# A routed expert stage whose loop is turned by one tile: the second down tile of a block opens the next iteration

## The chip, the cores and the metric

The kernel runs on one core of a Trainium2 chip. The metric is device time in microseconds (us), the median of several executions. Engines: TensorE (PE, with its weight load PEld) multiplies; VectorE (DVE), ScalarE (ACT) and GpSimd (POOL) work element by element; SyncE (SP) and, here, ACT and POOL issue DMAs. Each engine follows its own instruction stream and meets the others at semaphores.

## The reference

Three layers follow one another. Attention with hash buckets gives 1536 rows of 512 numbers; a mixture of experts sends each row to one of 8 experts; a feed-forward layer of width 2048 ends it.

```python
def _moe_ref(x, modality_id, w_gate, modality_bias, w1, w2):
    logits = x @ w_gate + modality_bias[modality_id]
    e_idx = np.argmax(logits, axis=1)
    ...
    for e in range(E):
        mask = e_idx == e
        ...
        h = np.maximum(x[mask] @ w1[e], 0.0)
        out[mask] = gate_w[mask, None] * (h @ w2[e])

def _moe2_ref(x, w_in, w_out, alpha):
    h = x @ w_in
    g = np.maximum(h, 0.0) + alpha * np.minimum(h, 0.0)
    return (g @ w_out).astype(np.float32)
```

## The kernel before

Every matrix product is made of three: an operand is split into a high part (ACT copies it, rounded) and a low part (DVE subtracts the high part), and hi*hi, lo*hi and hi*lo are added in one bank of PSUM.

The expert layer works on blocks of 256 rows ("slots") of one expert, sorted by expert; a block has two tiles of 128 rows. The number of blocks is only known on the chip (`n_blocks`, 7 here), so each engine runs a loop whose count it reads from a table. PE's turn through block i is, in `block(i)`:

1. up: 96 matmuls of 256 columns (L893 to L895) from the block's rows `xt` and `w1` into banks 0 to 3. ACT makes `ht_hi` of each bank (L1128), DVE `ht_lo` (L1533).
2. `turn_rows(i + 1)`: 8 transposes (L875) of the next block's rows, which POOL has gathered (L636).
3. down, `down_tile(0)`: 24 matmuls of 512 columns (L915, L917, L919) into bank 6. It waits for `ht_lo` pair by pair.
4. `down_tile(1)`: the same into bank 7, unless the block's second tile holds no rows. That bit is read from `half_table` (L924), and where it is set one matmul of zeros (L931) stands in for the tile. Here that is so for the fourth block alone.

ACT copies each down tile to `y_sb` and issues its store to DRAM (L1139, L1141). Where the next block belongs to another expert (the bit `switch`, set once here), ACT and DVE then split the new `w2`.

The last layer takes 3 groups of 512 rows. POOL gathers a group's rows (`x2g`, L695) and scales them by the gate (L701). `turn_tiles` on PE transposes them, 16 transposes (L948) into banks 0 to 3 for the first group; ACT and DVE split them into `x2_hi` and `x2_lo` (L1161, L1565). Then chunk after chunk of the width goes through `up` (L964 to L966), an activation (DVE L1576, L1579), the split of its result (`g_hi` L1169, `g_lo` L1584) and `down` (L974 to L976). Between the first transposes and the first `up` PE runs 9 matmuls of zeros, `keep_warm(WARM[2], 5)` (L823), whose result nobody reads. The chunks' weights are split as they come (`wi_hi` L1149, `wi_lo` L1554).

The order is the order in which the code is written, engine by engine; there is no scheduler.

Of the kernel before, what the change touches and what calls it, by code (L numbers as in the profile page):

```python
# [35 lines left out]
ACT = mybir.ActivationFunctionType  # L36
AX = mybir.AxisListType

P = 128
# [10 lines left out]
E, F = 8, 1024  # L50
FC = F // P
F2 = 2048
FC2 = F2 // P
BLOCK = 256
BT = BLOCK // P
# [7 lines left out]
WARM = (8, 12, 9, 3, 10, 3)  # L63
# [18 lines left out]
TB_NU, TB_E, TB_NB, TB_U = 0, 1, 1 + E, 2 + E  # L82
N_FIRST = TB_NB
TB_SW = TB_U + NBMAX + 2
# [35 lines left out]
def build(nc, q, k, v, proj, mod_id, w_gate, mod_bias, w1, w2, w_in, w_out, alpha, consts, out):  # L120
    ctx = ExitStack()
    with ctx:
        sem = lambda name: ctx.enter_context(nc.semaphore(name))

        def sb(stack, name, shape, dt):
            return stack.enter_context(nc.sbuf_tensor(name, shape, dt))
# [3 lines left out]
        y_dram = nc.dram_tensor("y_slots", [NBMAX * BLOCK, D], F32).ap()  # L130
        bank = ctx.enter_context(nc.psum_tensor("bank", [P, 8, 512], F32))
# [6 lines left out]
        table = sb(ctx, "table", [P, N_TABLE], I32)  # L138
# [84 lines left out]
        w2_hi, w2_lo = m("w2_hi", [P, FC, D], F32R), m("w2_lo", [P, FC, D], F32R)  # L223
        xg = m("xg", [P, BT, D])
        xt_hi, xt_lo = m("xt_hi", [P, KD, BLOCK], F32R), m("xt_lo", [P, KD, BLOCK], F32R)
        ht_hi, ht_lo = m("ht_hi", [P, FC, BLOCK], F32R), m("ht_lo", [P, FC, BLOCK], F32R)
        y_sb = m("y_sb", [P, BT, D])
# [67 lines left out]
        w1_ready, w2_ready = [sem("w1_rd0"), sem("w1_rd1")], [sem("w2_rd0"), sem("w2_rd1")]  # L295
        idx_set, rows_in = sem("idx_set"), [sem(f"rows_in{tt}") for tt in range(BT)]
        bx_made, bx_hi, bx_lo = sem("bx_made"), sem("bx_hi"), sem("bx_lo")
        h_made, h_hi, h_lo = sem("h_made"), sem("h_hi"), sem("h_lo")
        y_made, y_out, y_stored = sem("y_made"), sem("y_out"), sem("y_stored")
# [9 lines left out]
        block = ctx.enter_context(nc.Block())  # L309
# [399 lines left out]
        def _(pe):  # L709
# [110 lines left out]
            def keep_warm(count, b):  # L820

                for _ in range(count):
                    pe.matmul(bank[:, b, :], zeros_b[:, 0:P], zeros_b[:], start=True, stop=True)  # L823
# [30 lines left out]
            for s in range(1, TT):  # L854
                mm = pe.matmul(rank_ps[:, s * E:TT * E], ones_b[:], hot[:, 0:(TT - s) * E],
                               start=False, stop=True, skip_group_check=True)
# [3 lines left out]
            for c in range(TT):  # L860
                mm = pe.matmul(idx_ps, row_hot_b[:, c, :], tile_id_b[:, c].rearrange("p a s -> p (a s)"),
                               start=(c == 0), stop=(c == TT - 1))
# [19 lines left out]
            n_blocks = pe.value_load(table[0:1, TB_NB:TB_NB + 1], min_val=1, max_val=NBMAX)  # L882
            def block(i):
                u = pe.value_load(table[0:1, bass.ds(i + TB_U, 1)], min_val=0, max_val=E)
                pe.wait_ge(bx_lo, BT * (i + 1))
                for fp in range(FC // 2):
                    if fp % 2 == 0:
                        pe.wait_ge(w1_ready[fp // 2], u + 1)
                    for fc in (2 * fp, 2 * fp + 1):
                        dst = bank[:, fp, (fc % 2) * BLOCK:(fc % 2) * BLOCK + BLOCK]  # L890
                        fs = slice(fc * P, fc * P + P)
                        for kc in range(KD):
                            pe.matmul(dst, w1_hi[:, kc, fs], xt_hi[:, kc, :], start=(kc == 0), stop=False)  # L893
                            pe.matmul(dst, w1_hi[:, kc, fs], xt_lo[:, kc, :], start=False, stop=False)  # L894
                            mm = pe.matmul(dst, w1_lo[:, kc, fs], xt_hi[:, kc, :], start=False,  # L895
                                           stop=(kc == KD - 1))
                    mm.then_inc(h_made, 1)
                if isinstance(i, int):
                    pe.wait_ge(hot_made, PARTS)
                    pe.wait_ge(crow_made, 1)  # L900
                    for c in range(TT):
                        mm = pe.matmul(sort_ps, crow_hot[:, c, :], part_id[:, c].rearrange("p a s -> p (a s)"),
                                       start=(c == 0), stop=(c == TT - 1))
                    mm.then_inc(sort_made, 1)
                turn_rows(i + 1)

                def down_tile(tt):
                    ts = slice(tt * P, tt * P + P)
                    pe.wait_ge(y_out, BT * i + 1)
                    for fc in range(FC):  # L910
                        if tt == 0 and fc % 4 == 0:
                            pe.wait_ge(w2_ready[fc // 4], u + 1)
                        if tt == 0 and fc % 2 == 0:
                            pe.wait_ge(h_lo, 4 * i + fc // 2 + 1)
                        pe.matmul(bank[:, 6 + tt, :], ht_hi[:, fc, ts], w2_hi[:, fc, :],  # L915
                                  start=(fc == 0), stop=False)
                        pe.matmul(bank[:, 6 + tt, :], ht_hi[:, fc, ts], w2_lo[:, fc, :],  # L917
                                  start=False, stop=False)
                        mm = pe.matmul(bank[:, 6 + tt, :], ht_lo[:, fc, ts], w2_hi[:, fc, :],  # L919
                                       start=False, stop=(fc == FC - 1))  # L920
                    mm.then_inc(y_made, 1)

                pe.wait_ge(half_ready, 1)
                half = pe.value_load(half_table[0:1, bass.ds(i, 1)], min_val=0, max_val=1)  # L924
                down_tile(0)
                pe.wait_ge(sort_read, 1)
                with pe.If(half < 1):
                    down_tile(1)
                with pe.If(half > 0):
                    pe.wait_ge(y_out, BT * i + 1)  # L930
                    pe.matmul(bank[:, 7, :], zeros_b[:, 0:P], zeros_b[:], start=True, stop=True  # L931
                              ).then_inc(y_made, 1)

            block(0)
            with pe.Fori(1, n_blocks) as i:
                block(i)


# [40 lines left out]
                mm.then_inc(down_made, 1)  # L979

            turn_tiles(0, range(GT))
            keep_warm(WARM[2], 5)
            for grp in range(GROUPS):
                c0 = grp * FC2
                if grp:
# [23 lines left out]
        def _(act):  # L1009
# [91 lines left out]
            def split_w2(u):  # L1101
                for hf in range(2):
                    cs = slice(hf * 4, hf * 4 + 4)
                    act.wait_ge(w2_in[hf], 16 * (u + 1))
                    act.activation(w2_hi[:, cs], w2_raw[:, cs], ACT.Copy).then_inc(w2_hi_done[hf], 1)
# [10 lines left out]
            n_blocks = act.value_load(table[0:1, TB_NB:TB_NB + 1], min_val=1, max_val=NBMAX)  # L1116
# [3 lines left out]
            split_rows(0)  # L1120
            split_w1(0, (1,))
            split_w2(0)
            with act.Fori(0, n_blocks) as i:
                u = act.value_load(table[0:1, bass.ds(i + TB_U, 1)], min_val=0, max_val=E)
                switch = act.value_load(table[0:1, bass.ds(i + TB_SW, 1)], min_val=0, max_val=1)
                for fp in range(FC // 2):
                    act.wait_ge(h_made, 4 * i + fp + 1)
                    act.activation(ht_hi[:, 2 * fp:2 * fp + 2, :],  # L1128
                                   bank[:, fp, :].rearrange("p (a t) -> p a t", a=2),
                                   ACT.Relu).then_inc(h_hi, 1)  # L1130
                with act.If(switch > 0):
                    split_w1(u + 1, (0,))
                split_rows(i + 1)
                with act.If(switch > 0):
                    split_w1(u + 1, (1,))
                act.wait_ge(y_stored, 16 * BT * i + 1)
                for tt in range(BT):
                    act.wait_ge(y_made, BT * i + tt + 1)
                    act.activation(y_sb[:, tt, :], bank[:, 6 + tt, :], ACT.Copy).then_inc(y_out, 1)  # L1139
                    act.wait_ge(y_out, BT * i + tt + 2)  # L1140
                    act.dma_start(y_dram[bass.ds(i * BLOCK + tt * P, P)], y_sb[:, tt, :]).then_inc(y_stored, 16)  # L1141
                with act.If(switch > 0):
                    split_w2(u + 1)


            def split_in(c, f, par, early=False):
# [5 lines left out]
            def split_out(c, f, par, early=False):  # L1152
                if not early:
                    act.wait_ge(down_made, c - 1)
                act.activation(wo_hi[:, par, :], ff_raw[:, bass.ds(f, 1), 1, :].rearrange("p a n -> p (a n)"),
                               ACT.Copy).then_inc(wo_hi_done, 1)
# [12 lines left out]
                act.activation(g_hi[:, par, :], act2[:, par, :], ACT.Copy).then_inc(g_hi_done, 1)  # L1169

            act.wait_ge(ff_in, 16 * 2 * KD)
            act.wait_ge(y_made, BT * n_blocks)
            split_in(0, 0, 0, True)
            split_tiles(0, range(GT))
            split_in(1, 1, 1, True)
            split_out(0, 0, 0, True)

            def chunk(grp, f, par, first=False, last=False, tiles=()):
                c = f + grp * FC2
# [464 lines left out]
```

## Time and profile before

| | us |
|---|---|
| median of 3 executions | 742.98 (741.61 to 743.05) |
| profiled execution | 742.49 |
| its span | 740.6 |
| PE busy | 699.5 |
| PE's granted clock, mean | 0.981 of full speed |
| expert blocks on PE | 298.2 to 460.81 |
| last layer on PE | 460.81 to the end |

The span runs from the first to the last recorded instruction; 1.89 us of the profiled execution lie outside it. A line such as L964 is one of the kernel's lines. A row of the timeline gives start, duration, engine, line and operation, and in brackets how long the engine had been idle and what ended that. PE's durations overlap (a matmul is recorded as longer than the distance to the next), so the pace is read from starts. A row whose engine ends in q is work of that engine's sequencer: branches, register loads, DMA issues.

### The profile page before, as it was taken

How to read it: one execution, taken by the hardware profiler on the slowest of the kernel's cores; microseconds unless marked ns; L12 is line 12 of the kernel's file. 1: busy time of each engine (PE TensorE's matmuls, PEld its weight loads, DVE VectorE, ACT ScalarE, POOL GpSimd, SP SyncE). 2: the span in 40 equal slices, each digit the busy share in tenths (PEclk: the TensorE clock that was granted, in tenths of full speed). 3: DMA queues.
4: the chain of work that ended last, by engine and by line, in shares of the span. 5: the costliest groups of instructions: out<-in, count | busy, mean ns of one | idle time of the engine just before them, and what ended most of it. 6: DMA issues, size and time to landing. Idle time of an engine off the chain costs nothing.

```text
span 740.6 us, 12153 instructions
## 1 busy us (share of the span) xinstructions
PE 699.5 (94%) x4071; PEld 619.7 (84%) x4072; DVE 473.4 (64%) x884; ACT 355.1 (48%) x684; POOL 216.1 (29%) x303
## 2 busy tenths in 40 slices
PE   6789999999999993899999999999999999999995
PEld 4689999999999972788999988788888888888884
DVE  4769999999998868801226111756667666766663
ACT  2658888888888761511234122433343333433331
POOL 1745655556554632401111060500006100020002
PEclk9899999999999997999999999999999999999998
DMA  7966648566463004996101130200003000010001
GB/s 147 241 163 165 193 110 223 152 169 197 107 183 99 23 0 167 314 363 255 45 23 62 43 114 20 65 0 0 0 1 114 0 0 0 1 57 0 0 1 57
DMA packets 40381, 71.71 MB, mean 97 GB/s; under 512 B 7244, under 2 KB 19228, under 8 KB 39828
## 3 DMA queue, kind: packets, MB, share of 16 engines
q1 hardware_dynamic: 32644, 55.40, 26.6%
q0 software_dynamic: 3472, 10.55, 4.6%
q10 hardware_dynamic: 4224, 5.25, 2.4%
q8 instruction: 22, 0.36, 0.2%
q14 instruction: 19, 0.16, 0.1%
HBM read 33.98 MB, written 16.78 MB: 69 GB/s over the span
## 4 chain that ended last, share of the span: by engine, by line
PE 86%; POOL 3%; DMA 3%; issue 3%; DVE 2%; SPq 1%; ACT 1%; POOLq 0%; ACTq 0%; DVEq 0%
PE bank L795 8%; PE bank L964 6%; PE bank L974 6%; PE bank L966 6%; PE bank L965 6%; PE bank L976 6%; PE bank L975 6%; PE bank L814 4%; PE bank L779 4%; PE bank L816 4%; PE bank L780 4%; PE bank L915 3%; PE bank L919 3%; PE bank L917 3%; PE bank L895 3%; PE bank L894 3%
## 5 line engine op out<-in xcount | busy, mean ns | idle before, releaser
L1044 ACT ACTIVATE probs<-bank,raffine 128x768 f32<-128x768 f32 x96 | 95.4, 994 | 44.1 <-DVE raffine L1262 44.0
L1256 DVE TENSOR_REDUCE rmin<-bank 128x1 f32<-128x768 f32 x96 | 91.3, 951 | 12.2 <-PE bank L780 11.3
L1533 DVE SCALAR_TENSOR_TENSOR ht_lo<-bank,ht_hi 128x512 fp32r<-128x512 f32 x28 | 19.0, 689 | 100.7 <-ACT ht_hi L1128 100.7
L795 PE MATMUL bank<-cst,probs 128*128 128x128 f32 x576 | 80.7, 274 | 1.3 <-DVE pt_lo L1270 1.1
L681 POOL DMA_INDIRECT out<-o_sb,token_s x12 | 12.1, 1008 | 238.6 <-ACT o_sb L1196 158.4
L814 PE MATMUL bank<-pt_hi,v_split 128*128 128x384 f32 x192 | 72.9, 380 | 5.2 <-POOL pt_lo L578 4.5
L1270 DVE TENSOR_TENSOR pt_lo<-bank,pt_hi 128x384 fp32r<-128x384 f32 x128 | 70.2, 552 | 9.9 <-ACT pt_hi L1061 8.7
L964 PE MATMUL bank<-x_hi,wi_hi 128*128 128x512 f32 (+1 forms) x196 | 75.8, 387 | 0.7 <-DVE x_lo L1565 0.7
L974 PE MATMUL bank<-wo_hi,g_hi 128*128 128x512 f32 x192 | 75.1, 391 | 1.3 <-DVE g_lo L1584 1.3
L779 PE MATMUL bank<-ak,aq 128*128 128x384 f32 x192 | 71.0, 370 | 5.1 <-DMA bq<-q_hi 4.1
L795 PEld LDWEIGHTS bank<-cst,probs 128*128 128x128 f32 x576 | 67.8, 141 | 9.2 <-issue 4.4
L965 PE MATMUL bank<-x_lo,wi_hi 128*128 128x512 f32 (+1 forms) x196 | 75.4, 385 | 0.0
L966 PE MATMUL bank<-x_hi,wi_lo 128*128 128x512 f32 (+1 forms) x196 | 75.4, 385 | 0.0
L1149 ACT ACTIVATE wi_hi<-ff_raw 128x512 fp32r (+1 forms) x48 | 30.4, 632 | 92.9 <-PE bank L966 91.9
L976 PE MATMUL bank<-wo_hi,g_lo 128*128 128x512 f32 x192 | 74.7, 389 | 0.0
L975 PE MATMUL bank<-wo_lo,g_hi 128*128 128x512 f32 x192 | 74.7, 389 | 0.0
L1576 DVE TENSOR_SCALAR neg<-bank,alpha_sb 128x512 f32<-128x512 f32 x48 | 36.0, 750 | 55.5 <-PE bank L966 55.5
L578 POOL TENSOR_TENSOR pt_lo<-p_raw,pt_hi 128x384 fp32r<-128x384 f32 x64 | 64.6, 1010 | 5.1
L780 PE MATMUL bank<-bk,bq 128*128 128x384 f32 x192 | 66.0, 344 | 0.0
L816 PE MATMUL bank<-pt_lo,v_split 128*128 128x384 f32 x192 | 64.7, 337 | 0.0
L893 PE MATMUL bank<-xt_hi,w_hi 128*128 128x256 f32 x224 | 63.6, 284 | 0.9 <-DVE xt_lo L1494 0.9
L1061 ACT ACTIVATE pt_hi<-bank 128x384 fp32r<-128x384 f32 x128 | 59.1, 490 | 10.6 <-PE bank L795 8.6
(219 smaller groups left out, 1627.7 us busy)
## 6 DMA issues: line engine op xcount, KB each, us to landing
w_raw<-in_moe_w SPq DMA_DIRECT2D x8, 1024.0 KB, 11.9
y_slots<-zeros SPq DMA_DIRECT2D x13, 512.0 KB, 4.8
ak<-k_hi SPq DMA_DIRECT2D x28, 192.0 KB, 3.6
ff_raw<-in_moe_w_in SPq DMA_DIRECT2D x4, 1024.0 KB, 12.3
ff_raw<-in_moe_w_out SPq DMA_DIRECT2D x4, 1024.0 KB, 12.8
y_slots<-y_sb ACTq DMA_DIRECT2D x14, 256.0 KB, 2.0
aq<-q_hi SPq DMA_DIRECT2D x16, 192.0 KB, 3.6
aq<-q_lo SPq DMA_DIRECT2D x16, 192.0 KB, 4.0
```

Source lines behind the costliest of these rows:

```text
L779: pe.matmul(dst[:, hf], aq[:, par, hd, qs], ak[:, par, hd, cols], start=True, stop=False)
L780: mm = pe.matmul(dst[:, hf], bq[:, par, hd, qs], bk[:, par, hd, cols], start=False, stop=True)
L795: mm = pe.transpose(lane[1 + hf][:, t * P:t * P + P], probs[:, m % 3, kt * P:kt * P + P], C["ident"])
L814: pe.matmul(o_ps, v_split[:, head % 2, kt, :], pt_hi[:, buf, kt, :], start=(kt == 0), stop=False)
L816: mm = pe.matmul(o_ps, v_split[:, head % 2, kt, :], pt_lo[:, buf, kt, :], start=False, stop=(kt == QT - 1))
L964: pe.matmul(dst, wi_hi[:, par, ks], hi[:, kc, :], start=(kc == 0), stop=False)
L965: pe.matmul(dst, wi_hi[:, par, ks], lo[:, kc, :], start=False, stop=False)
L966: mm = pe.matmul(dst, wi_lo[:, par, ks], hi[:, kc, :], start=False, stop=(kc == KD - 1))
L974: pe.matmul(bank[:, tt, :], g_hi[:, par, ts], wo_hi[:, par, :], start=first, stop=False)
L975: pe.matmul(bank[:, tt, :], g_hi[:, par, ts], wo_lo[:, par, :], start=False, stop=False)
L976: mm = pe.matmul(bank[:, tt, :], g_lo[:, par, ts], wo_hi[:, par, :], start=False, stop=last)
L1044: act.activation(probs[:, m % 3, :].rearrange("p (a c) -> p a c", a=2), s_ps[m % 2], ACT.Exp, bias=raffine[:, col, 1:2], scale=raffine[:, ...
```

## The change

On PE the loop is turned: iteration i begins with the second tile of block i - 1 and ends with the first tile of block i. The second tile of the last block runs behind the 16 transposes of the last layer's first group, in the place of the 9 matmuls of zeros (which stay only for the case that the last block has no second tile). ACT follows: the second tile's copy and store, and the split of a new `w2`, open the next iteration, with two more table loads of their own; the last second tile is stored behind the splits of the last layer's first rows. ACT no longer waits for the last down tile before it splits for the last layer. DVE, POOL and SP are as before.

```diff
@@ -904,35 +904,41 @@
-                def down_tile(tt):
-                    ts = slice(tt * P, tt * P + P)
+                down_tile(i, u, 0)
+
+            def down_tile(i, u, tt):
+                ts = slice(tt * P, tt * P + P)
+                if tt == 0:
                     pe.wait_ge(y_out, BT * i + 1)
...
+            def second_tile(i, last=False):
 
                 pe.wait_ge(half_ready, 1)
                 half = pe.value_load(half_table[0:1, bass.ds(i, 1)], min_val=0, max_val=1)
-                down_tile(0)
                 pe.wait_ge(sort_read, 1)
                 with pe.If(half < 1):
-                    down_tile(1)
+                    down_tile(i, 0, 1)
                 with pe.If(half > 0):
-                    pe.wait_ge(y_out, BT * i + 1)
+                    if last:
+                        keep_warm(WARM[2], 7)
                     pe.matmul(bank[:, 7, :], zeros_b[:, 0:P], zeros_b[:], start=True, stop=True
                               ).then_inc(y_made, 1)
 
             block(0)
             with pe.Fori(1, n_blocks) as i:
+                second_tile(i - 1)
                 block(i)
...
             turn_tiles(0, range(GT))
-            keep_warm(WARM[2], 5)
+            second_tile(n_blocks - 1, last=True)
...
+            def store_second(done):
+
+                act.wait_ge(y_made, BT * done)
+                act.activation(y_sb[:, 1, :], bank[:, 7, :], ACT.Copy).then_inc(y_out, 1)
+                act.wait_ge(y_out, BT * done + 1)
+                act.dma_start(y_dram[bass.ds(done * BLOCK - P, P)], y_sb[:, 1, :]).then_inc(y_stored, 16)
+
+            block(0)
+            with act.Fori(1, n_blocks) as i:
+                store_second(i)
+                u = act.value_load(table[0:1, bass.ds(i + (TB_U - 1), 1)], min_val=0, max_val=E)
+                switch = act.value_load(table[0:1, bass.ds(i + (TB_SW - 1), 1)], min_val=0, max_val=1)
                 with act.If(switch > 0):
                     split_w2(u + 1)
+                block(i)
...
             act.wait_ge(ff_in, 16 * 2 * KD)
-            act.wait_ge(y_made, BT * n_blocks)
             split_in(0, 0, 0, True)
             split_tiles(0, range(GT))
             split_in(1, 1, 1, True)
             split_out(0, 0, 0, True)
+            store_second(n_blocks)
```

The order of PE's instructions at the loop's end and the start of the last layer, before. L915 to L919 are the last matmuls of the second down tile, L935 the loop's branch, L948 the transposes, L823 the matmuls of zeros, L964 the first `up`:

```order
L919 MATMUL bank<-w_hi,ht_lo 128x512
L927 UNCONDITIONAL_BRANCH
L929 COMPARE_AND_BRANCH
L931 MATMUL bank<-zeros_b 128x512 [waits y_out]
L929 UNCONDITIONAL_BRANCH
L935 REGISTER_ALU
L935 COMPARE_AND_BRANCH
L943 ISA
L948 MATMUL bank<-cst,x2g 128x128 [waits x2_gated,bx_lo]
...
L948 MATMUL bank<-cst,x2g 128x128 x3
L823 MATMUL bank<-zeros_b 128x512 x9
L964 MATMUL bank<-x_hi,wi_hi 128x256 [waits x2_ready,wi_ready]
```

The same place in the changed kernel (L922 is now the last matmul of a down tile, L940 the loop's branch, L954 the transposes, L929 the load of the half bit, L970 the first `up`):

```order
L922 MATMUL bank<-w_hi,ht_lo 128x512
L940 REGISTER_ALU
L940 COMPARE_AND_BRANCH
L949 ISA
L954 MATMUL bank<-cst,x2g 128x128 [waits x2_gated,bx_lo]
...
L954 MATMUL bank<-cst,x2g 128x128 x3
L929 TENSOR_LOAD half_table
L929 ISA x2
L931 COMPARE_AND_BRANCH [waits sort_read]
...
L931 UNCONDITIONAL_BRANCH
L933 COMPARE_AND_BRANCH
L970 MATMUL bank<-x_hi,wi_hi 128x256 [waits x2_ready,wi_ready]
```

The loop's branch and the transposes now follow the first down tile, and the second tile (in the rows left out behind L931) stands between the transposes and the first `up`.

ACT at the same place, before: L1139 copies the second down tile and L1141 stores it, L1123 is the loop's branch, L1149 splits the last layer's first weights, L1161 its rows:

```order
L1139 ACTIVATE y_sb<-bank 128x512 [waits y_made]
L1140 REGISTER_ALU
L1141 ISA [waits y_out]
L1141 DMA y_slots<-y_sb 128x512
...
L1123 COMPARE_AND_BRANCH
L1172 REGISTER_ALU [waits ff_in]
L1149 ACTIVATE wi_hi<-ff_raw 128x512 [waits y_made]
L1161 ACTIVATE x_hi<-bank 128x4x128 [waits x2_made] x4
```

And in the changed kernel (L1168, L1180 and L1174 are the last layer's splits, L1151 and L1153 the second tile's copy and store):

```order
L1156 COMPARE_AND_BRANCH
L1168 ACTIVATE wi_hi<-ff_raw 128x512 [waits ff_in]
L1180 ACTIVATE x_hi<-bank 128x4x128 [waits x2_made] x4
L1168 ACTIVATE wi_hi<-ff_raw 128x512
L1174 ACTIVATE wo_hi<-ff_raw 128x512
L1150 REGISTER_ALU
L1151 ACTIVATE y_sb<-bank 128x512 [waits y_made]
L1152 REGISTER_ALU
L1153 ISA [waits y_out]
L1153 DMA y_slots<-y_sb 128x512
```

The copy and the store of the last second tile moved behind seven splits.

## Rows read from the trace of the kernel before

**Rows 1.** The page, the chain that ended last: share of the span by engine.
```profile
PE 86%; POOL 3%; DMA 3%; issue 3%; DVE 2%; SPq 1%; ACT 1%; POOLq 0%; ACTq 0%; DVEq 0%
```

**Rows 2.** Waits, 290 to 480 us: engine, line, waited for: total, times, longest.
```profile
PE bank L974 <- DVE g_lo L1584: 1.0, 1, 1.0
PE bank L964 <- DVE x_lo L1565: 0.7, 1, 0.7
```

**Rows 3.** Windows: length, each engine's busy us (and instructions), PE's granted clock, DMA share, GB/s.
```profile
414.10:437.40 23.30, 23.30 (x154) 21.39 (x153) 3.96 (x6) 4.56 (x8) 7.83 (x9) 1.00 0.28 86
460.81:465.32 4.51, 3.85 (x26) 2.54 (x25) 2.03 (x4) 3.37 (x7) 2.49 (x3) 1.00 0.34 116
```

**Rows 4.** Timeline of PE, 454.9 to 474.5 us: start, duration, what.
```profile
455.37 0.39 PE L915 MATMUL bank<-w_hi,ht_hi 128*128 128x512 f32 x1
...
460.81 1.91 PE L948 MATMUL bank<-cst,x2g 128*128 128x128 f32 x16
462.56 2.10 PE L823 MATMUL bank<-zeros_b 128*128 128x512 bf16 x9
465.32 0.36 PE L964 MATMUL bank<-x_hi,wi_hi 128*128 128x256 f32 x1 [0.66 <-DVE x_lo L1565]
...
468.26 0.40 PE L964 MATMUL bank<-x_hi,wi_hi 128*128 128x512 f32 x1
...
470.79 0.39 PE L966 MATMUL bank<-x_hi,wi_lo 128*128 128x512 f32 x1
472.20 0.50 PE L974 MATMUL bank<-wo_hi,g_hi 128*128 128x512 f32 x1 [1.02 <-DVE g_lo L1584]
```

**Rows 5.** Timeline of ACT, 448 to 485 us.
```profile
455.56 0.60 ACT L1139 ACTIVATE y_sb<-bank 128x512 f32<-128x512 f32 x1 [4.79 <-PE bank L919]
...
462.55 0.63 ACT L1149 ACTIVATE wi_hi<-ff_raw 128x512 fp32r<-128x512 f32 x1 [0.94 <-ACT y_sb L1139]
463.08 2.04 ACT L1161 ACTIVATE x_hi<-bank 128x512 fp32r<-128x512 f32 x4
```

**Rows 6.** Timeline of DVE, 448 to 485 us.
```profile
463.90 2.47 DVE L1565 TENSOR_TENSOR x_lo<-bank,x_hi 128x512 fp32r<-128x512 f32 x4
...
468.47 0.75 DVE L1576 TENSOR_SCALAR neg<-bank,alpha_sb 128x512 f32<-128x512 f32 x1 [0.90 <-PE bank L966]
...
469.86 0.76 DVE L1554 TENSOR_TENSOR wi_lo<-ff_raw,wi_hi 128x512 fp32r<-128x512 f32 x1
470.64 1.50 DVE L1584 TENSOR_TENSOR g_lo<-act,g_hi 128x512 fp32r<-128x512 f32 x1
```

**Rows 7.** Timeline of POOL, 380 to 485 us.
```profile
435.52 6.21 POOL L701 TENSOR_SCALAR x2g<-x2g,gate_s 128x512 f32<-128x512 f32 x4
462.22 1.02 POOL L695 DMA_INDIRECT x2g<-y_slots,slot_s  x1 [20.50 <-PE bank L948]
...
467.83 6.35 POOL L701 TENSOR_SCALAR x2g<-x2g,gate_s 128x512 f32<-128x512 f32 x4
```

**Rows 8.** PE's sequencer, 430 to 465 us: ns min/median/max, first and last start.
```profile
L924 PEldq TENSOR_LOAD <-half_table x1: 298/298/298, 447.9 to 447.9; - x1
L924 PEldq SEQ_ASSERT  x1: 18/18/18, 448.5 to 448.5; - x1
L927 PEldq COMPARE_BRANCH  x1: 90/90/90, 451.3 to 451.3; - x1
L935 PEldq COMPARE_BRANCH  x2: 82/148/213, 433.8 to 457.1; - x2
```

**Rows 9.** ACT's sequencer, 385 to 465 us: its two table loads.
```profile
L1124 ACTq TENSOR_LOAD <-table x3: 548/550/552, 393.6 to 439.3; - x3
L1125 ACTq SEQ_ASSERT  x3: 18/18/18, 395.0 to 440.7; - x3
```

**Rows 10.** Change of expert: timeline of DVE, then chain of waits, start and us.
```profile
399.71 1.88 DVE L1533 SCALAR_TENSOR_TENSOR ht_lo<-bank,ht_hi 128x512 fp32r<-128x512 f32 x3
...
403.40 0.24 PE bank L915
```

More of the change, by code:

```diff
@@ L905, in block @@
                 turn_rows(i + 1)
-                def down_tile(tt):
-                    ts = slice(tt * P, tt * P + P)
+                down_tile(i, u, 0)
+            def down_tile(i, u, tt):
+                ts = slice(tt * P, tt * P + P)
+                if tt == 0:
                     pe.wait_ge(y_out, BT * i + 1)
[L910 to L921, printed above, removed]
+                for fc in range(FC):
+                    if tt == 0 and fc % 4 == 0:
+                        pe.wait_ge(w2_ready[fc // 4], u + 1)
+                    if tt == 0 and fc % 2 == 0:
+                        pe.wait_ge(h_lo, 4 * i + fc // 2 + 1)
+                    pe.matmul(bank[:, 6 + tt, :], ht_hi[:, fc, ts], w2_hi[:, fc, :],
+                              start=(fc == 0), stop=False)
+                    pe.matmul(bank[:, 6 + tt, :], ht_hi[:, fc, ts], w2_lo[:, fc, :],
+                              start=False, stop=False)
+                    mm = pe.matmul(bank[:, 6 + tt, :], ht_lo[:, fc, ts], w2_hi[:, fc, :],
+                                   start=False, stop=(fc == FC - 1))
+                mm.then_inc(y_made, 1)
@@ L1122, in _, with block @@
             split_w2(0)
-            with act.Fori(0, n_blocks) as i:
+            def block(i):
                 u = act.value_load(table[0:1, bass.ds(i + TB_U, 1)], min_val=0, max_val=E)
@@ L1136, in _ @@
                 act.wait_ge(y_stored, 16 * BT * i + 1)
[L1137 to L1141, printed above, removed]
+                act.wait_ge(y_made, BT * i + 1)
+                act.activation(y_sb[:, 0, :], bank[:, 6, :], ACT.Copy).then_inc(y_out, 1)
+                act.wait_ge(y_out, BT * i + 2)
+                act.dma_start(y_dram[bass.ds(i * BLOCK, P)], y_sb[:, 0, :]).then_inc(y_stored, 16)
+            def store_second(done):
[8 more added lines that the diff above has]
+                switch = act.value_load(table[0:1, bass.ds(i + (TB_SW - 1), 1)], min_val=0, max_val=1)
                 with act.If(switch > 0):
                     split_w2(u + 1)
+                block(i)
             def split_in(c, f, par, early=False):
```

## The prediction

> **What bounds the kernel now.** I read the page first. In the chain of work that ended last, PE holds 86% of the span [rows 1]: a change is worth what it takes off PE's own line, and nothing for what it takes off another engine. So I looked for where PE stands still near the code that changes. The waits of the stretch from 290 to 480 us name, besides the expert stage's first rows (which the change doesn't reach), two waits of PE, and both stand at the start of the last layer: 0.7 us for `x_lo` and 1.0 us for `g_lo` [rows 2]. Inside the expert blocks there is none: in the window of a whole block PE is busy for 23.30 of 23.30 us [rows 3]. The reader is to see two things in this: the loop's seams, where the change rearranges much, cost nothing today; and the passage to the last layer does.
>
> The timeline of PE shows that passage [rows 4]. The last block's second tile runs from 455.37 to 460.81. The 16 transposes start at 460.81, and at 462.56 the 9 matmuls of zeros, which compute nothing. The first `up` starts at 465.32. From 462.56 to 465.32, 2.76 us, PE does no work that counts, though 2.10 us of it are recorded as busy. What it really waits for is on ACT and DVE: `wi_hi` at 462.55, the four `x_hi` from 463.08 [rows 5], the four `x_lo` from 463.90 to 466.37 [rows 6]. That chain needs 5.56 us from the first transpose (466.37 - 460.81), of which PE has waited 4.51 when it may begin with the first half of the columns.
>
> **The change part by part.** All durations are from the profiled execution of 742.49 us, which lies 0.49 us below the median of 742.98; I take differences from it and apply them to the median.
>
> *The last second tile behind the transposes.* PE leaves the first tile at 455.37 and starts the transposes then. Nothing holds them: POOL finished scaling the first group at 441.73 [rows 7]. They take 1.75 us (462.56 - 460.81) and end at 457.12. The second tile takes 5.44 us (460.81 - 455.37) and ends at 462.56. In this time ACT and DVE split. ACT copies the first tile at 455.56, as now, stores it, and starts `wi_hi` as long after the transposes' start as now: now 462.55 - 460.81 = 1.74, behind the copy and store of the second tile; then 457.11, behind those of the first. The whole chain keeps its 5.56 us and ends at 460.93, before 462.56: 1.63 us to spare. The first `up` follows the second tile without a gap: 462.56 in place of 465.32, so **-2.76 us**. It is bounded from the other side by the chain's length: if it were 1.63 + 2.76 = 4.39 us longer, nothing would be gained. The nine matmuls of zeros (2.10 us) are no loss to the clock: it is granted at 1.00 (the 2.4 GHz level) in the window with them [rows 3], and real matmuls now stand in their place.
>
> *The late store.* ACT copies the last second tile behind its splits, near 462.8, and the store follows. Queued behind it on ACT is only the third `wi_hi`, which waits for the first `up`, 2.94 us long (468.26 - 465.32) [rows 4]; the copy takes 0.60 [rows 5]. Cost 0. Only the last group's gather needs this store, and that stands in POOL's order behind the whole second group.
>
> *The first `down`.* PE now waits for `g_lo`: the second `up` ends at 470.79 + 0.23 = 471.02 (0.23 is the pace of a 512-column matmul, 5.44 / 24), `down` starts at 472.20 [rows 4]. The chain to it starts with the end of the first `up`, and moves with it, so the wait stays, except for one thing. `g_lo` took 1.50 us here, from 470.64, though the similar subtraction before it (`wi_lo`) took 0.76 [rows 6], and POOL was scaling at the time, 467.83 to 474.18 [rows 7]. POOL's work starts on the transposes, so it moves by 5.44 us to 462.4 - 468.7, while `g_lo` moves by 2.76 to 467.88. It now meets the last quarter of POOL's work. If `g_lo` ran in the 0.76 of its neighbour, it would end at 468.64 and `down` start some 0.06 later, as now: 468.7 in place of 469.44 (472.20 - 2.76), 0.7 less wait. If it is stretched as before: 0. **I take -0.3**, nearer to the row's 1.50, since POOL is still busy at 467.88.
> The Trainium skill (SBUF — State Buffer, "SBUF: two separate sides") says that a DVE instruction with two SBUF inputs and a GpSimd instruction exclude each other for their whole length. By that, `wi_lo` at 467.10 would stand behind POOL's last quarter until 468.7, `g_lo` would end near 470.0, and the term would be +0.6. The trace agrees only in part: `wi_lo` at 469.86 lay wholly inside POOL's scaling and took 0.76.
>
> *The loop's seam on PE.* Six times the branch back (0.21 us) and the load of the half bit with its register steps (447.9 to 448.5, 0.6 us), with one compare of 0.09 (together 0.9 us of PE's sequencer) now stand between a block's two down tiles [rows 8]. They are hidden if the sequencer is that far ahead of the array. The compare in front of the second tile was passed at 451.3, and the second tile's first matmul started at 455.37: 4.1 us ahead. At the branch back it was 3.6 us ahead (433.8, against the next block at 437.4). 0.9 fits into 4.1, and the seam in front of `up` gets shorter. Cost 0; all of it exposed would be 6 x 0.9 = 5.4 us. The half bit's load no longer stands between the transposes and the first down tile; if it holds that tile at all, it is by less than 0.1 us in each of 7 blocks (an estimate from the window with no idle time) [rows 3]. Value 0, at best -0.6.
>
> *The seam on ACT.* Two more table loads, 1.4 us (393.6 to 395.0) [rows 9], delay a new `w2` and the next `ht_hi` in each of 6 iterations. Behind them wait DVE's `ht_lo`, and for that the first down tile. The tightest place is the change of expert: `ht_lo` from 399.71, its first of three ready at 400.4; the down tile starts at 403.40 [rows 10]. 1.4 of 3.0 us of slack are used: 0. In the other blocks the first `ht_hi` may come 1.4 us late, with three quarters of `up` still to run before the down tile asks for it. The new loads on ACT are of no account after that.
>
> *The rest.* DVE, POOL and SP issue the same instructions in the same order. The fourth block, whose second tile is empty, puts its one matmul of zeros behind the branch: covered by the 4.1 us too. Behind the first `down` everything is PE's own pace and moves by the sum.
>
> **Sum:** -2.76 - 0.3 + 0 + 0 = -3.06 us. Against the profiled execution 739.4 (span 737.5), against the median **739.9**.
>
> **The rivals.**
> *A. The seam is not covered (slower).* The place is the branch back between the down tiles. If PE's queue ran dry there, each of 6 seams would cost 0.9 us: 742.98 - 2.76 + 5.4 = 745.6. It decides once the lead falls below 0.9 us at the seam; it becomes slower than before at more than 0.5 us a seam. For it: the first down tile is the one that waits pair by pair for `ht_lo`, which keeps the sequencer back. Against it: those waits are in the trace already, and the lead behind them is 4.1 us.
> The Trainium skill (Runtime: NRT & Kernel Launch, "Instruction fetch mechanics") says that a taken branch to code outside the window held by the sequencer forces a fetch by DMA before it goes on; by that each seam could cost more than 0.9 and this rival would gain. No row here shows such a stall at today's branch back, which jumps as far.
> *B. The splits are not ready.* ACT, freed from the wait for the last tile, leaves its loop late, or the splits are stretched by POOL's gathers, which start with the transposes as now. From 1.63 us on, each us is lost; 3 us would give 741.3, 4.4 us would give 742.7. For it: POOL, DVE and ACT start together. Against: they do so today, and the chain has its 5.56 us with that in it.
> *C. The gain is given back at the first `down`.* `wi_lo` and `g_lo` both wait for POOL: +0.6, so 742.98 - 2.76 + 0.6 = 740.8.
> *D. Everything falls well:* -2.76 - 0.7 - 0.6, so 738.9.
>
> **How the numbers follow.** Forecast 0.71 (its own range 739.4 to 740.5, by the bounds of the `g_lo` term and half a microsecond of the median's scatter), A 0.07, B 0.07 (half of it within 0.2% of before), C 0.10, D 0.05. The range from 738.8 to 741.6 leaves out A and the worse half of B. A measurement of this kernel can tell 0.2%, 1.5 us, from no change: faster means under 741.5. Faster: 0.71 + 0.10 + 0.05 + half of B, some 0.88, of which I take off 0.02 for scatter; same 0.07; slower 0.07.
>
> **What would show it.** In the profile after: the transposes (L954) near 455.4, the second tile right behind them, no matmul of zeros there, the first `up` (L970) at 462.6 with no idle time; `x_lo` ending near 460.9; POOL's gathers from 456.8; a wait at the first `down` between 0.3 and 1.2 us; no idle time of PE at any seam, and PE's sequencer at the half bit's load 3 us ahead of the array. The prediction is wrong if idle time stands in front of a second tile, if blocks last longer than 23.3 us, or if the first `up` waits for `x_lo`.

## The result and the profile after

| | before | changed |
|---|---|---|
| median, us | 742.60 (6 runs) | 739.34 (6 runs, 737.69 to 740.19) |
| profiled execution, us | 742.49 | 739.09 |
| its span, us | 740.6 | 737.1 |
| PE busy, us | 699.5 | 697.1 |

The ratio is 0.9956, 95% interval 0.9943 to 0.9968: 3.3 us faster, clear of noise. The forecast was 3.06 us less: 739.9, taken from the 742.98 of the first three executions before, or 739.5 from the 742.60 of all six.

PE's timeline at the passage to the last layer, in the changed kernel (start, duration, what; L954 are the transposes, L918 to L922 the second tile, L970 the first `up`, L980 the first `down`), answers to [rows 4]:

```profile
455.35 1.91 PE L954 MATMUL bank<-cst,x2g 128*128 128x128 f32 x16
457.01 0.48 PE L918 MATMUL bank<-w_hi,ht_hi 128*128 128x512 f32 x1
...
462.36 0.39 PE L922 MATMUL bank<-w_hi,ht_lo 128*128 128x512 f32 x1
462.59 0.28 PE L970 MATMUL bank<-x_hi,wi_hi 128*128 128x256 f32 x1
...
465.46 0.40 PE L970 MATMUL bank<-x_hi,wi_hi 128*128 128x512 f32 x1
...
468.70 0.50 PE L980 MATMUL bank<-wo_hi,g_hi 128*128 128x512 f32 x1 [0.33 <-DVE g_lo L1603]
```

No bracket stands at 462.59: `up` follows the tile at once, 2.73 us earlier than 465.32. At the first `down` the difference to 472.20 has grown to 3.50 us, which is the whole change of the span. Of the 0.77 added there, 0.70 is the wait for `g_lo`; the other 0.07 is the first `up`, which takes 2.87 us (to 465.46) where it took 2.94, its first matmul no longer following a stop. Up to the last block nothing had moved: the transposes start at 455.35, and the first tile ended at 455.37 before. (The 24 matmuls of the last tile itself take 5.58 us and the transposes 1.66, together 7.24 in place of the 7.19 reckoned.)

The splits beside that tile, ACT's timeline and then DVE's, answer to [rows 5, 6]:

```profile
455.61 0.60 ACT L1144 ACTIVATE y_sb<-bank 128x512 f32<-128x512 f32 x1 [4.85 <-PE bank L922]
...
456.90 0.63 ACT L1168 ACTIVATE wi_hi<-ff_raw 128x512 fp32r<-128x512 f32 x1 [0.70 <-ACT y_sb L1144]
457.44 2.04 ACT L1180 ACTIVATE x_hi<-bank 128x512 fp32r<-128x512 f32 x4
...
462.79 0.60 ACT L1151 ACTIVATE y_sb<-bank 128x512 f32<-128x512 f32 x1 [2.27 <-PE bank L922]
```

```profile
458.25 2.48 DVE L1584 TENSOR_TENSOR x_lo<-bank,x_hi 128x512 fp32r<-128x512 f32 x4
...
467.06 0.99 DVE L1573 TENSOR_TENSOR wi_lo<-ff_raw,wi_hi 128x512 fp32r<-128x512 f32 x1
467.97 0.68 DVE L1603 TENSOR_TENSOR g_lo<-act,g_hi 128x512 fp32r<-128x512 f32 x1
```

`x_lo` ends at 460.73, 1.86 us before `up` asks for it. `g_lo` takes 0.68 where it took 1.50, and the `wi_lo` ahead of it 0.99 where it took 0.76. POOL's timeline shows its scaling from 462.18 on, to 468.37 [rows 7]:

```profile
456.76 1.02 POOL L695 DMA_INDIRECT x2g<-y_slots,slot_s  x1 [15.05 <-PE bank L954]
...
462.18 6.19 POOL L701 TENSOR_SCALAR x2g<-x2g,gate_s 128x512 f32<-128x512 f32 x4
```

The seams show no idle time. A block is 23.28 us long and PE is busy for all of it (a window with the columns of [rows 3]):

```profile
414.10:437.38 23.28, 23.28 (x153) 21.36 (x153) 3.96 (x6) 4.56 (x8) 7.83 (x9) 1.00 0.28 85
```

### The profile page after: what moved, and what is told of

It reads as the page before. It is cut to its first block, busy times and chain, and to the rows that moved or that the text cites. A ratio compares the mean times of both kernels' runs of the same rounds, so it can differ in the third digit from the quotient of the medians.

```text
span 737.1 us, 12181 instructions
## 1 busy us (share of the span) xinstructions
PE 697.1 (95%) x4062; PEld 618.8 (84%) x4063; DVE 472.9 (64%) x884; ACT 355.1 (48%) x684; POOL 215.8 (29%) x303
## 4 chain that ended last, share of the span: by engine, by line
PE 87%; POOL 3%; DMA 3%; issue 2%; DVE 2%; SPq 1%; ACT 1%; POOLq 0%; ACTq 0%; DVEq 0%
PE bank L795 8%; PE bank L980 6%; PE bank L972 6%; PE bank L971 6%; PE bank L970 6%; PE bank L982 6%; PE bank L981 6%; PE bank L814 4%; PE bank L779 4%; PE bank L816 4%; PE bank L780 4%; PE bank L918 3%; PE bank L920 3%; PE bank L922 3%; PE bank L895 3%; PE bank L894 3%
## 5 line engine op out<-in xcount | busy, mean ns | idle before, releaser
L970 PE MATMUL bank<-x_hi,wi_hi 128*128 128x512 f32 (+1 forms) x196 | 75.8, 386 | 0.0
L980 PE MATMUL bank<-wo_hi,g_hi 128*128 128x512 f32 x192 | 75.1, 391 | 0.6 <-DVE g_lo L1603 0.6
L1168 ACT ACTIVATE wi_hi<-ff_raw 128x512 fp32r (+1 forms) x48 | 30.4, 633 | 92.6 <-PE bank L972 91.9
```

Source lines behind the costliest of these rows:

```text
L970: pe.matmul(dst, wi_hi[:, par, ks], hi[:, kc, :], start=(kc == 0), stop=False)
L980: pe.matmul(bank[:, tt, :], g_hi[:, par, ts], wo_hi[:, par, :], start=first, stop=False)
```

## The experiments

Each set of kernels ran beside the kernel before on its own chip, so ratios to it are compared, not medians.

### The loop turned, the passage left as it was

```diff
+            second_tile(n_blocks - 1)
             turn_tiles(0, range(GT))
-            second_tile(n_blocks - 1, last=True)
+            keep_warm(WARM[2], 5)
...
+            store_second(n_blocks)
             act.wait_ge(ff_in, 16 * 2 * KD)
...
-            store_second(n_blocks)
```

> The loop is turned as in the changed kernel, on PE and ACT, but the last block's second tile runs in front of the last layer's transposes, the 9 matmuls of zeros stay behind them, and ACT stores that tile before it splits. If the whole gain is the passage to the last layer and the seams are hidden (the prediction), this is as before: 742.6, within 1 us, and the first up waits for x_lo again. If the turned loop itself gains, because the half bit's load no longer stands between the transposes and the first down tile, it is up to 0.6 us faster than before. If the seams cost and the passage gained more than 3.3 us, it is slower than before, by 6 times what a seam costs (0.1 us a seam would be 743.2).

Measured: ratio 0.9999 (0.9984 to 1.0013), 743.15 against 742.81. Its waits of PE from 452 to 475 us (the columns of [rows 2]) are those of before:

```profile
PE bank L980 <- DVE g_lo L1604: 1.0, 1, 1.0
PE bank L970 <- DVE x_lo L1585: 0.6, 1, 0.6
```

So turning the loop costs and gives nothing measurable: the half bit's load in front of the first down tile had been free, and its place at the seam is free too. The interval alone would still allow a gain of 0.6 us; the windows of a block, 23.30 us before and 23.28 in the changed kernel, leave 0.02 us a block. The gain is all in the passage. DVE's timeline also shows `g_lo` back at its old length, with POOL's scaling starting 2.82 us ahead of it (2.81 before):

```profile
470.42 0.75 DVE L1574 TENSOR_TENSOR wi_lo<-ff_raw,wi_hi 128x512 fp32r<-128x512 f32 x1
471.20 1.50 DVE L1604 TENSOR_TENSOR g_lo<-act,g_hi 128x512 fp32r<-128x512 f32 x1
```

### ACT held until the last tile is made

```diff
             act.wait_ge(ff_in, 16 * 2 * KD)
+            act.wait_ge(y_made, BT * n_blocks)
             split_in(0, 0, 0, True)
```

> The changed kernel, but ACT waits for the last second tile before it makes the last layer's first splits, as it did before. PE's order stays. If the gain comes from the splits running beside that tile, all of it goes: the chain of splits then starts at 462.6 + 0.2 instead of 456.9, and x_lo ends near 467, so the first up starts about 3.4 us late, its first half being able to start a little earlier: 742 to 743. Rival: it was PE's order alone (transposes first, no matmuls of zeros) that gained; then 739 to 740. Since no matmuls of zeros fill the wait, PE stands still for about 3 us; the granted clock of the next microseconds shows what that does.

Measured: 1.0008 (0.9998 to 1.0017). One wait put back takes all of the gain; PE's new order alone is worth nothing in time. PE's timeline, then windows of the stop and of what follows it:

```profile
463.75 0.36 PE L970 MATMUL bank<-x_hi,wi_hi 128*128 128x256 f32 x1 [2.99 <-DVE x_lo L1585]
...
464.88 0.41 PE L970 MATMUL bank<-x_hi,wi_hi 128*128 128x256 f32 x1
465.10 0.41 PE L971 MATMUL bank<-x_lo,wi_hi 128*128 128x256 f32 x1
...
467.72 0.28 PE L972 MATMUL bank<-x_hi,wi_lo 128*128 128x256 f32 x1
467.83 0.28 PE L970 MATMUL bank<-x_hi,wi_hi 128*128 128x256 f32 x1
```

```profile
461.00:463.75 2.75, 0.00 (x0) 0.03 (x1) 2.21 (x4) 2.75 (x6) 2.75 (x3) 1.00 0.18 72
463.75:469.50 5.75, 5.75 (x30) 5.53 (x31) 3.39 (x6) 1.79 (x4) 2.05 (x2) 0.70 0.12 46
```

After 2.99 us without work the clock is granted at half (1.2 GHz): matmuls of 256 columns stand 0.21 us apart from 464.2 to 467.4, then 0.12. The first `up` takes 4.44 us (463.75 to 468.19) in place of 2.87: 1.6 us. In the kernel before, with the matmuls of zeros in the wait, it kept the pace of 0.12. That is what they were for, and the changed kernel can drop them because real matmuls take their place.

The equality with the kernel before is a sum of three. Counted from the end of the last block's first tile, the first `up` starts after 10.35 us (9.95 before, 7.24 changed), so the held ACT by itself takes back the whole 2.73 us and 0.4 more. The half clock adds 1.5 us against the kernel before. And POOL, whose scaling is done at 465.80 here, leaves the first `g_lo` alone, so that the first `down` waits 0.21 us instead of 1.02. Together that is 1.1 us more than before in this profile, within the interval's upper end of 1.3.

### POOL's second group later, on both kernels

```diff
                         pool.wait_ge(x2_made, tile - GT + 1)
+                    if grp == 1 and tt == 0:
+                        pool.wait_ge(down_made, 3)
```

On the kernel before:

> The kernel before, but POOL starts the second group's gathers and scaling only after the third down of the last layer, so that it does nothing beside the first g_lo. If the 1.50 us of that g_lo is POOL's scaling beside it, g_lo falls to 0.69 and PE's wait at the first down from 1.0 to about 0.3: 742.6 - 0.75 = 741.85. Rival: the long g_lo has another cause (its neighbour on ACT, the place in the loop) and stays 1.5: 742.6.

Measured: 0.9987 (0.9976 to 0.9999), 1.2 us by the medians. DVE's timeline and PE's first `down`:

```profile
469.07 0.68 DVE L1556 TENSOR_TENSOR wi_lo<-ff_raw,wi_hi 128x512 fp32r<-128x512 f32 x1
469.85 0.69 DVE L1586 TENSOR_TENSOR g_lo<-act,g_hi 128x512 fp32r<-128x512 f32 x1
```

```profile
470.59 0.50 PE L976 MATMUL bank<-wo_hi,g_hi 128*128 128x512 f32 x1 [0.21 <-DVE g_lo L1586]
```

Without POOL beside it `g_lo` takes 0.69, and the wait falls from 1.02 to 0.21: the 0.8 us were POOL's. On the changed kernel:

> The changed kernel with POOL's gathers and scaling of the second group held until the third down of the last layer. In the kernel before, the same hold took away most of PE's wait for the first g_lo. If the change had already moved g_lo out of POOL's way (g_lo 0.68 us, the wi_lo ahead of it 0.99), only the 0.3 us of wi_lo are left to gain here, and the wait at the first down falls from 0.33 to near 0: as the changed kernel, at most 0.3 us less. Rival: POOL still costs the changed kernel as much as the one before: 0.8 to 1.0 us less.

Measured: 0.9953 (0.9936 to 0.9970), against 0.9959 (0.9946 to 0.9973) for the changed kernel in the same set. The two can't be told apart by time. In the trace both subtractions take 0.68 and 0.69, and the wait is 0.2 where it was 0.4:

```profile
466.55 0.68 DVE L1575 TENSOR_TENSOR wi_lo<-ff_raw,wi_hi 128x512 fp32r<-128x512 f32 x1
467.34 0.69 DVE L1605 TENSOR_TENSOR g_lo<-act,g_hi 128x512 fp32r<-128x512 f32 x1
```

So the change had collected most of this term by moving DVE's work against POOL's. The changed kernel's own repeat:

> The changed kernel itself, unchanged, so that the other kernels of this comparison stand beside it on the same chip: some 3.3 us faster than before.

It gave 739.95 against 742.72. Its `wi_lo` took 1.03 and its `g_lo` 0.68: the collision falls as in the first profile of the changed kernel.

Where POOL takes hold can be read from its single instructions. Two of the kernel before, then the last one of the changed kernel:

```profile
469.38 1.56 POOL L701 TENSOR_SCALAR x2g<-x2g,gate_s 128x512 f32<-128x512 f32 x1
470.92 1.55 POOL L701 TENSOR_SCALAR x2g<-x2g,gate_s 128x512 f32<-128x512 f32 x1
```

```profile
466.81 1.56 POOL L701 TENSOR_SCALAR x2g<-x2g,gate_s 128x512 f32<-128x512 f32 x1
```

Before, `wi_lo` ends at 470.62, 1.24 us after 469.38, and `g_lo` at 472.14, 1.22 after 470.92. In the changed kernel `wi_lo` ends at 468.05, 1.24 after 466.81. So a subtraction that runs in the first half microsecond of POOL's instruction ends 1.2 us after its start, as if its own 0.68 us began only 0.55 us behind it. `g_lo` of the changed kernel starts 1.16 us behind it and isn't touched.

### How much the seam covers

The loads are put in front of every second tile; ten, three and five of them:

```diff
                 half = pe.value_load(half_table[0:1, bass.ds(i, 1)], min_val=0, max_val=1)
+                for _ in range(10):
+                    half = pe.value_load(half_table[0:1, bass.ds(i, 1)], min_val=0, max_val=1)
                 pe.wait_ge(sort_read, 1)
```

> The changed kernel with ten more loads of the same bit in front of every second tile, some 0.55 us of PE's sequencer each, 5.5 us in all. If the sequencer runs 2.8 us ahead of the array at the loaded bit (429.2 against a second tile at 432.0) and that lead is the cover, 5.5 - 2.8 = 2.7 us show at each of the 6 seams of the loop, and at the last tile 2.7 less what its lead differs: 16 to 19 us slower than the changed kernel. If the sequencer's queue made no cover at all, 7 x 5.5 = 38 us; if seams never matter, 0. A long idle time also brings the clock down, which would add some us more.

Measured: 1.0519 (1.0505 to 1.0532), 41 us over the changed kernel, more than twice what was expected. By the time alone the rival without any cover, 38 us, would fit better; the trace decides. PE's sequencer between 345 and 356 us (the columns of [rows 8]), PE's waits from 290 to 520, and PE's timeline at that seam:

```profile
L931 PEldq TENSOR_LOAD <-half_table x10: 297/301/548, 347.4 to 353.5; - x10
L931 PEldq SEQ_ASSERT  x10: 18/18/18, 348.0 to 354.1; - x10
```

```profile
PE bank L918 <- issue: 24.1, 6, 5.1
PE bank L893 <- issue: 5.1, 1, 5.1
```

```profile
350.04 0.39 PE L922 MATMUL bank<-w_hi,ht_lo 128*128 128x512 f32 x1
354.31 0.78 PE L918 MATMUL bank<-w_hi,ht_hi 128*128 128x512 f32 x1 [3.88 <-issue]
354.89 0.63 PE L920 MATMUL bank<-w_lo,ht_hi 128*128 128x512 f32 x1
355.32 0.63 PE L922 MATMUL bank<-w_hi,ht_lo 128*128 128x512 f32 x1
```

Ten loads take 6.7 us (347.4 to 354.1), not 5.5. From 350.27, where the first tile ends, to 354.31 PE has 4.04 us of nothing, so 6.7 - 4.04 = 2.7 us were covered; expected were 2.8. Without cover all 6.7 would show. The idle time is 29.2 us in all (24.1 + 5.1). The rest is the clock. At each of the 7 places 7 to 14 matmuls of 512 columns stand 0.43 us apart in place of 0.23 (half clock), or, behind the empty tile, 24 of 256 columns 0.21 apart in place of 0.12: 1.5 to 2.9 us a place, some 14 us in this profile, whose execution of 783.50 us lies 2.5 over the median. At two of the places the clock falls only 1.5 us after work has resumed. The lead was sized right, the load and the clock were not.

> The changed kernel with three more loads of the half bit in front of every second tile. With ten, each load took 0.65 us of PE's sequencer (492.1 to 498.6 for ten) and 4.0 of the 6.5 us showed as idle time of PE at a seam (350.27 to 354.31), so 2.5 us were covered. Three loads are 1.95 us, under 2.5: nothing shows, 3.3 us under before like the changed kernel. Rival: the cover is not a fixed lead of the queue, and part of every load shows: 4.0 / 6.5 of 1.95, 1.2 us at each of 7 seams, 8 us slower than the changed kernel.

Measured: 0.9958 (0.9940 to 0.9976), as the changed kernel. The trace shows no wait at the loop's seams, but 0.92 us in front of the last second tile, and 0.39 behind the fourth block, whose second tile is empty:

```profile
389.33 0.38 PE L893 MATMUL bank<-xt_hi,w_hi 128*128 128x256 f32 x1 [0.39 <-issue]
456.77 0.49 PE L918 MATMUL bank<-w_hi,ht_hi 128*128 128x512 f32 x1 [0.92 <-issue]
```

There the lead is thinner. In the changed kernel the compare in front of the last tile is passed at 455.7 and the tile starts at 457.01: 1.3 us; at a seam it is 429.2 against 432.03, 2.8 us. The matmuls ahead explain it. PE's sequencer is through with the first down tile at 428.0, 4.0 us ahead of 432.03, which is some 18 matmuls of 512 columns. At the last tile it is through with the transposes at 454.9, 2.1 us ahead of 457.01: again some 18 matmuls, but 16 of them are transposes of 0.10 us each. The branch, the load and the compare then take 1.2 us of the one lead, and the load and the compare 0.8 of the other.

> Five more loads in front of every second tile: 3.25 us, 0.75 over the 2.5 us of cover. If the cover is a fixed lead, 0.75 us of idle time show at each of the loop's 6 seams and a little at the last: 4.5 to 5.3 us slower than the changed kernel, some 1.5 us slower than before. Whether so short a stop also brings the clock down is open: if it does as after 4.0 us, 1.7 us more at each seam, 16 us slower than the changed kernel. Rival, as for three loads: 2.0 us at each seam, 14 us.

Measured: 1.0042 (1.0026 to 1.0058), 0.83% or some 6 us over the changed kernel. Four seams show 0.37 to 0.45 us, the empty tile 1.66, the last tile 1.89: 5.2 us. One of the four, and the last tile:

```profile
343.98 0.49 PE L918 MATMUL bank<-w_hi,ht_hi 128*128 128x512 f32 x1 [0.45 <-issue]
...
462.93 0.49 PE L918 MATMUL bank<-w_hi,ht_hi 128*128 128x512 f32 x1 [1.89 <-issue]
```

Counted from where the matmul before it (343.15) gives way at the 0.23 pace, the first of these stops is 0.60 us, against 5 x 0.67 - 2.7 = 0.65 by the fixed lead. The matmuls behind it keep the 0.23 pace (344.76, 344.99, 345.22), and so do those behind the stop of 1.89 us (463.49, 463.73, 463.95): neither brought the clock down. The fixed lead is the right picture; the rival, a share of every load, would have shown at every seam for three loads.

### The waiting transposes behind the first down tile of block 0

```diff
-                turn_rows(i + 1)
-
-                down_tile(i, u, 0)
+                if isinstance(i, int):
+                    down_tile(i, u, 0)
+                    turn_rows(i + 1)
+                else:
+                    turn_rows(i + 1)
+                    down_tile(i, u, 0)
```

> The changed kernel with one more move: in block 0 alone, PE runs the first down tile before the transposes of block 1's rows, which still wait for their gather there (2.1 us idle at 311 us, and then 3.4 us at half the matmul pace). The turned loop has the second tile behind them as cover for the splits. If PE's wait for the gathered rows is real time on PE's line, block 0's stretch from 310.3 to 326.1 shrinks from 15.8 to 0.9 + 48 x 0.227 = 11.8 us: 4.0 us, so 735.3. Rival: something else arrives then (the next gather is issued some 3 us later, and the DMA engines are full at that time), and the wait comes back before block 2 or in the splits: 737 to 739.

Measured: 0.9885 (0.9868 to 0.9903), 733.93. PE's timeline: the wait of 2.14 us at 313.08 of the changed kernel is gone, and the 8 transposes follow the tile without a bracket:

```profile
308.12 0.64 PE L902 MATMUL bank<-part_id,crow_hot 128*128 128x84 bf16 x12
...
314.11 1.03 PE L875 MATMUL bank<-cst,xg 128*128 128x128 f32 x8
...
320.47 0.28 PE L893 MATMUL bank<-xt_hi,w_hi 128*128 128x256 f32 x1
```

From the sort's matmuls to block 1 it is 12.35 us; in the changed kernel 309.83 to 326.10, 16.27. That is 3.9, as expected: the wait of 2.14 us, and 1.8 us of the half clock that followed it, in which matmuls stood 0.43 us apart from 313.55 to 316.7. The time fell by more (1.2% against 0.4%). In this profile PE reached block 0 1.7 us earlier as well, a stretch that the edit doesn't touch; the profiles of the other kernels reach it between 308.2 and 311.5, so a part of this can be scatter, which isn't shown. With POOL's second group later on top:

> Both moves on the changed kernel: in block 0 the first down tile ahead of the waiting transposes, and POOL's second group later. The traces say 3.9 us for the first (block 0 from the sort matmuls to block 1: 12.4 in place of 16.3 us) and up to 0.3 for the second: 4.0 us under the changed kernel, 7.3 under before. Rival: the 8.9 us by which the first of the two beat the kernel before is real in full, for a cause further up that I haven't found; then 5.6 under the changed kernel.

Measured: 0.9895 (0.9881 to 0.9910), 734.94 against 739.95 for the changed kernel beside it: 5.0 us, of which the trace shows 4.1 in block 0 (311.46 to 327.95 there, 309.57 to 321.92 here) and 0.2 at the first `down`. The last 0.7 lies within the intervals and stays open. Either kernel beats the one before by 1.1% or 1.0%, and the changed one by 0.7% or 0.6%.

## Why the prediction was right

- *The last second tile behind the transposes, -2.76.* Measured -2.73 (465.32 to 462.59). The chain of splits ended 1.86 us early, forecast 1.63; ACT left its loop 0.2 us sooner than reckoned. The held ACT shows that this concurrence is the cause, and not the order of PE's instructions: with PE's order kept, the first `up` comes 3.11 us later.
- *The first `down`, -0.3.* The one term that was mis-sized. The stretch up to it gained 0.77 us more than the first term (3.50 - 2.73): 0.70 at the wait itself, which is the bound that the prediction gave, and 0.07 in the first `up`. The value was taken near the 1.50 of the old row because POOL would still be busy at 467.88. It was, until 468.37, and `g_lo` took 0.68 all the same; the collision fell on `wi_lo`, which took 0.3 us over its 0.68. The Trainium skill (SBUF — State Buffer, "SBUF: two separate sides") says that the loser is blocked for the other's whole instruction. By that the term would have been +0.6. The trace agrees that POOL's scaling and these subtractions disturb each other, but not for whole instructions. POOL's single instructions, shown above, each held a subtraction for about half a microsecond. An estimate from these rows: had POOL's last instruction started where the prediction had it, at 467.15 (468.7 - 1.55), `wi_lo` would have ended near 468.4 and `g_lo` near 469.0, and the term would have been -0.3 to -0.4. POOL came 0.3 us earlier. The prediction had no picture of where in POOL's work a subtraction is held; its -0.3 was a choice between two bounds.
- *The seam on PE, 0.* Shown by the turned loop alone (0.9999) and by the doses. The lead that I took from the old trace, 4.1 us, less the 0.9 us of new work, was to leave 3.2; the doses found 2.7. The lead in front of the branch is 4.0, but the new work takes 1.2 (428.0 to 429.2): between branch, load and compare stand register steps that the 0.9 left out. At the last tile I had looked for about 3 us of lead in the profile, and it was 1.3, because the transposes ahead of it are short: right in effect, wrong in number. Three more loads there did show.
- *The seam on ACT, 0.* The next block's first `ht_hi` is late by 0.9 us (441.73 in place of 440.81), and nothing asks for it.
- *The late store, 0.* It is copied at 462.79, and no wait follows from it.
- The rivals: A (seam exposed) fell by the turned loop alone; B (splits late) had 1.86 us to spare; C (given back at `down`) is the reverse of what happened; D's 0.7 at the `down` came true, its 0.6 from the moved load did not. The total, 3.3 us by the medians against 3.06, is off by less than their scatter.

## What to carry to other kernels

A loop can be turned so that a piece of work without successors in its iteration stands beside the next stage's latency; what it brings is the wait at the exit, and it needs the other engines freed from waiting for that piece too. Before adding register loads or branches at a seam, read how far the sequencer runs ahead of the array there: below that lead they are free, above it each costs in full, and a stop of some us costs the clock on top. When a change shifts two engines against each other, their collisions are drawn anew; take both outcomes as bounds.

## What the runs showed of the hardware

- After stops of 0.45, 0.92, 1.66 and 1.89 us PE worked on at full speed. After stops of 2.14 us (block 0 of the changed kernel), 2.99 and 3.4 to 5.1 us it worked at half clock for 3 to 6 us. Around 2 us it went either way: in block 0, behind four transposes, a stop of 1.79 us (the kernel before) and one of 1.99 (three more loads) were followed by half clock, and one of 2.01 (five more loads) was not.
- PE's sequencer was some 18 matmuls ahead of the array: 4.0 us where they had 512 columns, 2.1 us where 16 of them were transposes of 128. New work of 1.2 and 0.8 us left 2.8 and 1.3.
- Next to POOL's scaling (1.55 us an instruction) a DVE subtraction of two SBUF operands took 0.76, 0.99, 1.03 or 1.50 us, or its usual 0.68. Where it was stretched, here and in the other profiles, it ended 1.22 to 1.25 us after the start of a POOL instruction. The third group shows it again in the changed kernel: POOL's instructions start at 566.86, 569.96 and 571.50, and subtractions of 0.94, 0.71 and 1.48 us end at 568.11, 571.19 and 572.74. Those that started 0.57 us or more behind such a start took 0.68 or 0.69. One that started 0.39 us ahead of it (`wo_lo` at 472.07 before) took 0.68 as well, and there POOL's instruction took 1.72.
- PE's load of the table entry at the start of a block took 0.60 us by the median in the changed kernel, and 0.32 before. It is covered, and its cause stays open.
